# Attention decays: a ring of three half buffers, the cap as a relu, rounding to int32 on ScalarE

### What does this kernel compute?

```python
B, H, S, D = q.shape                                  # 4, 8, 768, 48
mag = np.sqrt(a_re * a_re + a_im * a_im)
scale = np.minimum(mag, 0.999) / (mag + 1e-06)
a_re_n, a_im_n = (a_re * scale, a_im * scale)
for t in range(S):
    ar, ai = (a_re_n[:, :, t, :, None], a_im_n[:, :, t, :, None])
    new_re = ar * S_re - ai * S_im
    new_im = ar * S_im + ai * S_re
    kv = np.einsum('bhd,bhe->bhde', k[:, :, t], v[:, :, t])
    S_re, S_im = (new_re + kv, new_im)
    y[:, :, t] = np.einsum('bhd,bhde->bhe', q[:, :, t], S_re)
...
x = np.ascontiguousarray(attn_out.transpose(0, 2, 1, 3)).reshape(B * S, H * D)
x = _moe_ref(x=x, **moe_kwargs)
return _moe2_ref(x=x, **moe2_kwargs)
```

### What was edited?

The tile `t1` goes. The decays' real and imaginary parts each had one tile, in two halves; now three halves each form a ring, so the load of the first half of chunk n+2 no longer waits for chunk n+1, and it is issued between the packs of the two halves. The square of the imaginary part goes to `en` (to `keys[1]` for chunk 1). The capped half logarithm, min(0.5*l, ln 0.999), was one VectorE operation; now ScalarE computes relu(ln 0.999 - 0.5*l), the cap's constant is moved into the bias of the correction's Ln, and the scan of the levels subtracts. The inverse and its correction are written in place in `mg`. The angles are no longer brought into turns before the scan; ScalarE scales the scan's result and writes it as int32, which rounds it, and VectorE scales and subtracts in one operation. The table sets are named in three places. The two scans of a chunk now come before its two subtractions.

```diff
--- before.py
+++ after.py
...
         gate = at(HALF // P * RUN, BF16)
+        turns = sn.bitcast(I32)
...
         def half(t, g):
...
+        def re_of(n, g):
+            return (half(are, 0), half(are, 1), half(spare, 0))[(2 * n + g) % 3]
+
+        def im_of(n, g):
+            return (half(aim, 0), half(aim, 1), half(spare, 1))[(2 * n + g) % 3]
+
+        def tiles_of(piece):
+            return piece.rearrange("p (j t) -> p j t", t=P)
+
         def by_tile(t, g):
...
                         sp.dma_start(dst, src).then_inc(ev(f"packed{g}"), 16)
+                    if g == 0 and a == 2 and n + 2 < NC:
+                        load_decays(n + 2, 0)
                     if g == 1 and a == 2 and n + 2 < NC:
-                        for one in range(2):
-                            load_decays(n + 2, one)
+                        load_decays(n + 2, 1)
...
                     pack(n, g)
+                    if n == 0 and g == 0:
+                        load_decays(2, 0)
                 if n + 1 < NC:
...
             link(pool.memset(by_run(gate)[:, :, 0:2], 0.0))
+            link(pool.memset(cap_log[:, :], LN_CAP))
+            link(pool.memset(cap_inverse[:, :], 1.0 / 0.999))
             pool.memset(half_pi[:, :], math.pi / 2).then_inc(ev("constants"), 1)
...
             def magnitude(n, g):
...
                 pool.wait_ge(ev("carried"), 2 * (n - 1) + g + 1)
-                pool.tensor_tensor(half(mg, g), half(mg, g), half(t1, g), ALU.add).then_inc(ev("mag2"), 1)
+                pool.tensor_tensor(half(mg, g), half(mg, g), half(im_squared(n), g), ALU.add).then_inc(ev("mag2"), 1)
             def log_steps(n, g):
...
                 pool.wait_ge(ev("tangent"), 2 * n + 2)
-                pool.wait_ge(ev("halved"), 2 * n + g + 1)
+                pool.wait_ge(ev("shortfall"), 2 * n + g + 1)
                 pool.wait_ge(ev("corrections"), 2 * n + g + 1)
-                pool.tensor_tensor(in_run(t2, g), in_run(t2, g), by_tile(t1, g), ALU.subtract).then_inc(ev("log_steps"), 1)
+                pool.tensor_tensor(in_run(t2, g), in_run(t2, g), by_tile(mg, g), ALU.add).then_inc(ev("log_steps"), 1)
             def pack_sines(n, g, a):
...
                     act.activation(half(mg, g), half(mg, g), ACT.Ln).then_inc(ev("log_mag"), 1)
+                    act.wait_ge(ev("log_mag"), 2 * n + g + 1)
+                    if n == 0:
+                        act.wait_ge(ev("runs_cleared"), 2)
+                    act.activation(in_run(t2, g), by_tile(mg, g), ACT.Relu, scale=-0.5, bias=cap_log[:, 0:1])\
+                       .then_inc(ev("shortfall"), 1)
                     yield
...
             def inverses(n):
+                act.preload_act_table_set("natural_log_exp_and_others")
                 for g in range(2):
...
                     act.wait_ge(ev("log_mag"), 2 * n + g + 1)
-                    act.activation(half(t1, g), half(mg, g), ACT.Exp, scale=-0.5).then_inc(ev("inverted"), 1)
+                    act.activation(half(mg, g), half(mg, g), ACT.Exp, scale=-0.5).then_inc(ev("inverted"), 1)
                     yield
...
             def corrections(n):
...
                     act.wait_ge(ev("inverted"), 2 * n + g + 1)
-                    act.activation(half(t1, g), half(t1, g), ACT.Ln, scale=1e-6, bias=1.0).then_inc(ev("corrections"), 1)
+                    act.activation(half(mg, g), half(mg, g), ACT.Ln, scale=1e-6 / 0.999, bias=cap_inverse[:, 0:1]).then_inc(ev("corrections"), 1)
                     if g == 1:
...
                     act.activation(in_run(cs, g), in_run(cs, g), ACT.Arctan, scale=-1.0).then_inc(ev("angles"), 1)
-                    act.wait_ge(ev("angles"), 2 * n + g + 1)
-                    act.activation(in_run(cs, g), in_run(cs, g), ACT.Copy, scale=1.0 / TWO_PI).then_inc(ev("in_turns"), 1)
+                    yield
+
+            def rounds(n):
+
+                for g in range(2):
+                    act.wait_ge(ev("scanned"), 2 * n + g + 1)
+                    act.activation(by_tile(turns, g), in_run(t3, g), ACT.Copy, scale=1.0 / TWO_PI).then_inc(ev("rounded"), 1)
+                    yield
+
+            def rounds_and_squares(n):
+
+                for _ in zip(rounds(n), squares(n + 1)):
                     yield
...
             def waves(n):
...
             def decays(n):
+                act.preload_act_table_set("natural_log_exp_and_others")
                 for g in range(2):
...
                     yield
+                    if 1 <= n < NC - 1:
+                        act.wait_ge(ev("mag2"), 2 * (n + 1) + g + 1)
                     act.activation(by_tile(en, g), in_run(t2, g), ACT.Exp, scale=-1.0).then_inc(ev("decayed"), 1)
...
             def chunk_waves(n):
...
                 yield from angles(n)
-                yield from squares(n + 1) if n + 1 < NC else (None, None)
+                yield from rounds_and_squares(n) if n + 1 < NC else rounds(n)
                 yield from waves(n)
...
             for g in range(2):
-                act.wait_ge(ev(f"decays_in{g}"), 32)
-                act.activation(half(t1, g), half(aim, g), ACT.Square).then_inc(ev("first_im_squared"), 1)
-                act.activation(in_run(t3, g), by_tile(are, g), ACT.Ln).then_inc(ev("log_re"), 1)
-            for stage in (log_mags(0), inverses(0), corrections(0), angles(0), squares(1), waves(0), decays(0),
+                act.wait_ge(ev(f"decays_in0{g}"), 32)
+                act.activation(half(im_squared(0), g), im_of(0, g), ACT.Square).then_inc(ev("first_im_squared"), 1)
+                act.activation(in_run(t3, g), tiles_of(re_of(0, g)), ACT.Ln).then_inc(ev("log_re"), 1)
+            for stage in (log_mags(0), inverses(0), corrections(0), angles(0), rounds_and_squares(0), waves(0), decays(0),
                           log_res(1), log_mags(1)):
...
                     u = 2 * n + g
-                    dve.wait_ge(ev("in_turns"), u + 1)
+                    dve.wait_ge(ev("angles"), u + 1)
                     if n >= 1:
...
                     yield
-                    dve.tensor_tensor_scan(all_runs(t3, g), gate, all_runs(cs, g), 0.0, ALU.mult, ALU.add)                       .then_inc(ev("scanned"), 1)
-                    dve.wait_ge(ev("scanned"), u + 1)
-                    yield
-                    dve.tensor_scalar(by_tile(sn, g), in_run(t3, g), MAGIC, MAGIC, ALU.add, ALU.subtract).then_inc(ev("rounded"), 1)
+                    dve.tensor_tensor_scan(all_runs(t3, g), gate, all_runs(cs, g), 0.0, ALU.mult, ALU.add).then_inc(ev("scanned"), 1)
+                    yield
+                for g in range(2):
+                    u = 2 * n + g
                     dve.wait_ge(ev("rounded"), u + 1)
                     yield
-                    dve.tensor_tensor(in_run(t3, g), in_run(t3, g), by_tile(sn, g), ALU.subtract).then_inc(ev("reduced"), 1)
+                    dve.scalar_tensor_tensor(in_run(t3, g), in_run(t3, g), 1.0 / TWO_PI, by_tile(turns, g), ALU.mult, ALU.subtract)\
+                       .then_inc(ev("reduced"), 1)
                     dve.wait_ge(ev("reduced"), u + 1)
-                    dve.tensor_copy(by_run(cs, g)[:, :, 1], by_run(t3, g)[:, :, RUN - 1]).then_inc(ev("carried"), 1)
+                    dve.tensor_scalar(by_run(cs, g)[:, :, 1], by_run(t3, g)[:, :, RUN - 1], TWO_PI, None, ALU.mult).then_inc(ev("carried"), 1)
                     yield
...
             def levels(n):
...
                     dve.wait_ge(ev("log_steps"), 2 * n + g + 1)
-                    dve.tensor_tensor_scan(all_runs(t2, g), gate, all_runs(t2, g), 0.0, ALU.mult, ALU.add).then_inc(ev("levels"), 1)
-                    yield
-
-            def halves_(n):
-
-                for g in range(2):
-                    dve.wait_ge(ev("log_mag"), 2 * n + g + 1)
-                    if n >= 1:
-                        dve.wait_ge(ev("decayed"), 2 * (2 * (n - 1) + g + 1))
-                    dve.tensor_scalar(in_run(t2, g), by_tile(mg, g), 0.5, LN_CAP, ALU.mult, ALU.min).then_inc(ev("halved"), 1)
+                    dve.tensor_tensor_scan(all_runs(t2, g), gate, all_runs(t2, g), 0.0, ALU.mult, ALU.subtract).then_inc(ev("levels"), 1)
                     yield
...
             def products(n):
...
             def first_magnitudes():
...
                 for g in range(2):
-                    dve.wait_ge(ev(f"decays_in{g}"), 32)
-                    dve.tensor_tensor(half(mg, g), half(are, g), half(are, g), ALU.mult).then_inc(ev("first_re_squared"), 1)
+                    dve.wait_ge(ev(f"decays_in0{g}"), 32)
+                    dve.tensor_tensor(half(mg, g), re_of(0, g), re_of(0, g), ALU.mult).then_inc(ev("first_re_squared"), 1)
                     dve.wait_ge(ev("first_re_squared"), g + 1)
                     dve.wait_ge(ev("first_im_squared"), g + 1)
-                    dve.tensor_tensor(half(mg, g), half(mg, g), half(t1, g), ALU.add).then_inc(ev("mag2"), 1)
```

(52 more changed lines are left out.)

### What did one profiled run look like?

The page is one execution under the profiler, slowest core; times in us unless marked ns, Lnnn a source line. Parts: engine busy times, 40 slices in busy tenths (PEclk is TensorE's granted clock), DMA queues, the critical chain, the costliest instruction groups (busy, mean ns, idle before and its releaser), DMA issues.

```text
span 877.7 us, 15041 instructions
## 1 busy us (share of the span) xinstructions
PE 744.6 (85%) x5483; PEld 554.5 (63%) x5483; DVE 466.8 (53%) x1248; ACT 320.2 (36%) x589; POOL 216.0 (25%) x280
## 2 busy tenths in 40 slices
PE   0086988899984279999999999999869999999997
PEld 0075978888883245555565655566536788877885
DVE  6979999999945746555464646463303500000000
ACT  7889898987611011111112121112111222222221
POOL 0345564745251010201111111112612210000000
PEclk9999899888986569997999999999969999999999
DMA  8294966868451313222140505063332899988991
GB/s 284 61 275 99 274 154 219 189 214 215 118 138 28 116 57 111 89 75 97 33 166 28 171 28 171 28 243 127 124 104 80 307 362 372 322 310 301 326 325 59
DMA packets 93100, 149.24 MB, mean 170 GB/s; under 512 B 21781, under 2 KB 70577, under 8 KB 92272
## 3 DMA queue, kind: packets, MB, share of 16 engines
q1 hardware_dynamic: 65584, 116.12, 39.8%
q0 software_dynamic: 11328, 23.80, 9.4%
q10 hardware_dynamic: 16128, 8.52, 3.5%
HBM read 112.58 MB, written 19.93 MB: 151 GB/s over the span
## 4 chain that ended last, share of the span: by engine, by line
PE 64%; DVE 12%; issue 6%; DMA 5%; SPq 5%; ACT 5%; another core or an unknown queue 1%; POOL 1%; ACTq 0%; DVEq 0%; POOLq 0%
PE bank L975 15%; PE bank L988 14%; PE bank L1093 9%; PE bank L1102 9%; PE bank L927 6%; SPq L282 5%; DMA arena<-in_a_im 3%; PE bank L860 2%; PE bank L1012 2%; DMA arena<-sorted 2%; PE bank L964 1%; DVE arena L1178 1%; DMA arena<-arena 1%; PE bank L1001 1%; DVE arena L1193 1%
## 5 line engine op out<-in xcount | busy, mean ns | idle before, releaser
L975 PE MATMUL bank<-arena 128*128 128x384 f32 x384 | 145.7, 514 | 0.0
L988 PE MATMUL bank<-arena 128*128 128x384 f32 x384 | 142.1, 505 | 0.0
L860 PE MATMUL bank<-arena 96*128 96x224 f32 (+1 forms) x384 | 89.5, 397 | 16.6 <-ACT arena L611 9.6
L1093 PEld LDWEIGHTS bank<-arena 128*128 128x128 f32 x816 | 94.1, 192 | 5.4 <-ACT arena L767 0.9
L1093 PE MATMUL bank<-arena 128*128 128x128 f32 x816 | 94.7, 275 | 0.7 <-ACT arena L767 0.7
L1102 PE MATMUL bank<-arena 128*128 128x384 f32 x272 | 93.4, 486 | 0.0
L860 PEld LDWEIGHTS bank<-arena 96*128 96x128 f32 x384 | 79.9, 228 | 21.0 <-issue 14.7
L409 POOL DMA_DIRECT2D arena<-arena x129 | 72.0, 569 | 81.9 <-DVE arena L1218 76.5
L988 PEld LDWEIGHTS bank<-arena 128*128 128x128 f32 x384 | 69.1, 193 | 34.7
L975 PEld LDWEIGHTS bank<-arena 128*128 128x128 f32 x384 | 68.6, 194 | 35.1 <-issue 3.0
L1671 DVE SCALAR_TENSOR_TENSOR arena<-bank,arena 128x384 f32<-128x384 f32 x17 | 10.5, 616 | 148.9 <-PE bank L1102 148.9
(11 more groups left out here) (266 smaller groups left out, 1160.9 us busy)
## 6 DMA issues: line engine op xcount, KB each, us to landing
arena<-in_moe_w SPq DMA_DIRECT2D x50, 1536.0 KB, 7.7
arena<-arena POOLq DMA_DIRECT2D x47, 144.0 KB, 3.6
arena<-arena SPq DMA_DIRECT2D x46, 144.0 KB, 3.7
arena<-in_v SPq DMA_DIRECT2D x6, 1024.0 KB, 10.0
arena<-in_a_re SPq DMA_DIRECT2D x12, 384.0 KB, 4.3
arena<-in_a_im SPq DMA_DIRECT2D x12, 384.0 KB, 4.9
arena<-in_q SPq DMA_DIRECT2D x12, 384.0 KB, 6.6
arena<-in_k SPq DMA_DIRECT2D x12, 384.0 KB, 7.4
```

Of the source, the lines that this page charges most:

```text
L860: mm = pe.matmul(bank[i][:, to:to + width], keys[p][0:SD, j * KW + e * P:j * KW + (e + 1) * P], queries[p][0:SD, from_:from_ + width], sta ...
L975: mm = pe.matmul(pP[f % 2][:, 0:CAP], w1_sb[p][:, kt * FF + f * P:kt * FF + (f + 1) * P], xeT[p][:, kt * CAP:(kt + 1) * CAP], start=(kt == ...
L988: mm = pe.matmul((pY, pKV)[m % 2][:, 0:DM], hT[p][:, f * CAP + t * P:f * CAP + (t + 1) * P], w2_sb[p][:, f * DM:(f + 1) * DM], start=(f == ...
L1093: mm = pe.matmul(slot_hidden[f % 4][:, 0:P], w1_sb[p][:, kt * FF + f * P:kt * FF + (f + 1) * P], xeT[p][:, kt * P:(kt + 1) * P], start=(kt ...
```

### How long did it take before?

| | |
|---|---|
| median of 3 runs | 858.9 us |
| lowest, highest | 855.28, 862.5 us |
| span of the profiled execution | 877.7 us |
| TensorE busy | 744.6 us (85%) |
| VectorE busy | 466.8 us (53%) |
| ScalarE busy | 320.2 us (36%) |
| GpSimd busy | 216.0 us (25%) |
| first matmul | 48.17 us |

### What was predicted before the run?

The prediction took VectorE as the tightest engine in attention: 11 us saved there and 2 us lost in the prologue, -9 us in sum. It forecast 850 us, 839 to 862 in 8 cases of 10.

### Did it help?

The kernel now needs 1.1% more time.

The changed kernel is slower: 867.8 us median of 6 runs (860.67 to 870.33) against 858.1 us for the kernel before in the same series. The ratio is 1.0113, with a 95% interval of 1.008 to 1.0146, so about 9.7 us (7 to 12.5 by the interval). The profiled execution of the kernel before was itself a long one (span 877.7 us; the one after has 868.6 us), and lost its time behind attention, so the two traces are compared by milestones of the attention stage and not by their spans.

What follows compares the result with a forecast made beforehand.

Steps and rivals of the forecast that it cites:

- The first waves start about 2 us later, with nothing to hide it: Prologue, ScalarE tight: relus ahead of the first exponentials and squares behind the rounding were to cost about 2 us.
- The ring loads a half earlier: Attention chunks: earlier decay loads should remove most of the 8.4 us that the squares wait for the decays.
- VectorE loses 2.2 us a chunk: Attention: rounding and capped half leave VectorE, 2.2 us for each of six chunks; five in the saturated stretch give 11 us.
- VectorE is the tightest engine: Attention, to near 240 us: VectorE busy 39.48, 37.56 and 38.20 us in stretches of 40, ScalarE and TensorE about 35.
- should reach the end of the kernel: Work behind attention starts when attention ends, so time saved on VectorE there was to shorten the whole kernel; 11 us.
- The strongest way to the other side: Attention: rounding on ScalarE adds VectorE-ScalarE round trips; 1.5 us lost in each of 12 halves would give 868 us.
- The table load spared, the relu's and the rounding's price on ScalarE: ScalarE: relu and rounding, about 12 x 1.04 us with bias operands; one table load of 1.28 us a chunk saved, 7.7 us.

### Why was the prediction wrong?

The prediction was 850 us, 8 us faster; measured was 867.8 us, 9.7 us slower. The main cause of the measured outcome: the first chunk's factors are made in a prologue with nothing beside them, and the change put more in front of the pack transfers that TensorE's first matmul waits for. In the traces the first matmul moved from 48.17 to 57.04 us, which is 8.9 of the 9.7 us, and the attention behind it took what it took before (222.2 and 222.1 us from the first matmul to its last logits, where single executions of other variants took 218.9 to 226.9 us). Three edits to the prologue alone took the loss away: with the first load of the ring moved behind the packs, ScalarE's five pack issues moved ahead of chunk 1's logarithms, and chunk 1's squares moved ahead of the roundings, the same change had its first matmul at 48.71 us and a time of 858.8 us, a ratio to before of 0.9992 (0.9958 to 1.0026).

Point by point:

- *"The first waves start about 2 us later, with nothing to hide it", as the whole cost of the prologue.* This step failed by its size: 2 us were allowed, and the first matmul came 8.9 us later. The prediction followed ScalarE's queue only up to the first waves. Those came 3.5 us later: 2.6 us up to the first Exp (0.7 of it the inputs' arrival, 1.9 the two relus of chunk 0), 1.3 given back by the spared table load, and 2.1 for roundings and squares that now alternate (1.39 us late at the first Arctan, 3.52 at the first sine). Behind them two more relus, of chunk 1, stood ahead of the pack transfers that ScalarE's own queue issues: these began 5.6 us late (43.52 against 37.88 us). With those packs issued ahead of chunk 1's logarithms and relus, and nothing else changed, the kernel took 861.9 us, first matmul at 52.03 us.
- *"The ring loads a half earlier", counted as a gain alone.* In the steady chunks it did what was said: the squares' 8.4 us of waiting for the decays went. In the prologue the same load is issued at 42.28 us, ahead of the packs TensorE waits for; the issue of the five packs grew from 4.14 to 6.68 us and the last transfer from 5.70 to 8.41 us. With that load put behind the packs the kernel took 861.2 us, the issues 5.26 us and the transfer 5.60 us. How much each part is worth is known only roughly: three executions with the changed prologue had the first matmul at 57.04, 55.42 and 54.93 us, so moving the load gave 2.7 to 4.8 us there and moving the packs 2.9 to 5.0 us.
- *VectorE loses 2.2 us a chunk, 11 us in five.* Only partly: it lost 5 us. The rounding and the capped half did go, 13.4 us in twelve halves, but the carry of the second half (six columns of angles handed to the next chunk) fell onto GpSimd's addition of the squares: the two subtractions now follow each other directly, GpSimd is released by the first and adds while VectorE wants to write the second carry. That took 1.67 in place of 0.17 us in four chunks, 6.0 us in all. With GpSimd's addition left out all carries took 0.17 us.
- *"VectorE is the tightest engine" and so what it loses "should reach the end of the kernel".* This is the step that failed in the main term, the 11 us of gain, of which nothing measurable came. VectorE was busy 38 of 40 us, yet with 5 us less work on it (186.3 against 191.5 us from the first matmul to the last logits) that stretch stayed at 222 us. With the prologue's loss removed by the three edits the time was that of before, 858.8 us, and not 850. With GpSimd's addition left out, VectorE had another 6.5 us less to do up to the fifth chunk, that stretch was 0.8 us shorter and the whole kernel about 3 us, with an uncertainty of about 4. So a busy share near 1 did not make VectorE's work the time of this loop, where VectorE, ScalarE and TensorE each execute their own queue in order and wait for each other. ScalarE, for one, waited 8.4 us for the decays before and 14.4 us for VectorE's scan ahead of the rounding after.
- *The strongest way to the other side, 1.5 us of round trip in each of 12 halves, 868 us.* It named the measured time by luck, for another reason. With the rounding back on VectorE, and so without the round trips, the chunks at TensorE were no shorter (159.9 us for four, against 156.3), and with the round trips kept and only the prologue's order changed the loss was gone (858.8 us).
- *The table load spared, the relu's and the rounding's price on ScalarE.* Held: 0.94 and 0.84 us each, and one load of 1.283 us a chunk less. The Trainium skill, "ScalarE: Activation LUTs", section "Table sets: the hidden batching unit", says that one set holds both exp and ln, so that a logarithm and an exponential need one load; the trace agrees: with that set named, the load between the exponentials and the correction's logarithm is gone, 24 loads in place of 30.

Still open is what sets a steady chunk's 39 us. TensorE's granted clock may bear on it. From the first matmul to the fifth chunk the eight traces, one execution each of eight kernels, showed

| | us | granted clock |
|---|---|---|
| GpSimd's addition left out | 155.5 | 0.93 |
| the changed kernel | 156.3 | 0.91 |
| before | 158.7 | 0.89 |
| rounding back on VectorE | 159.9 | 0.88 |
| ScalarE's packs earlier | 161.0 | 0.91 |
| ring load behind the packs | 161.4 | 0.88 |
| carry in another form | 163.1 | 0.84 |
| prologue's order put right | 166.1 | 0.84 |

The longer stretches mostly have the lower clock, with one exception (161.0 us at 0.91). No run changed the clock alone, so how much of the missing gain it took is not shown.

### What carries over to other kernels?

A saving per iteration and a cost in the prologue are different money: here the prologue was paid in full and the loop paid nothing back. Follow each in-order queue in the prologue up to the first instruction of the engine that will run the loop, the DMA issues in a compute engine's queue among them, and ask of each thing ahead of them whether anyone needs it yet. When a load is made earlier, look at whose transfers it now stands in front of; in the first iteration it may be those that everyone waits for.

### What did the runs show of the hardware?

On operands in SBUF, VectorE and GpSimd shut each other out for whole instructions in every such pair below. A six-column operation took 1.67 us in place of 0.17 us while GpSimd added 768 columns, in the form with one tensor operand and in the form with two; GpSimd's addition in turn began while VectorE subtracted 768 columns and took 2.40 us; it was over 1.68 us after the subtraction's end, and the same size of addition took 1.68 us with VectorE out of its way. In the kernel before, the first such addition, beside VectorE's operations on PSUM, took 1.84 us and held up nobody. Where VectorE's two scans came just behind the start of the second addition, the addition took 5.30 us in both kernels, and ended 1.6 us after the scans. With the addition left out all carries took 0.17 us. The Trainium skill, "SBUF — State Buffer", section "SBUF: two separate sides", says that the port pair shared by the two engines is an exclusive lock held for the whole instruction, and that a VectorE operation with two SBUF inputs needs it against a GpSimd operation that reads SBUF; the second form of the carry has two SBUF inputs, and its 1.67 us agree.

ScalarE's DMA issues did not cost a fixed time. The same five took 4.14 us before, 6.68 us in the kernel after and 5.26 us with the ring load moved away; in two more executions with the changed prologue they took 6.50 and 7.67 us, and one of the five alone took 2.17 us. ScalarE's own work stands behind them in its queue: ScalarE was idle for 3.0 us before and 5.8 us after until they were through.
